# Mixture-of-experts stage: second product begun before the last transposes, a raw ring of eight weight units, splits freed by the first product, and output scaling moved into the next tile

## The edit

Four things are changed in the experts, and one in the loads ahead of them.

1. On PE, the first chunk of the second product (three matmuls) stands between the transposes of the next tile's rows and the transposes of the second half of `hs`. Before, the whole second product followed those. The wait for bank 7 and for the first half of `hT` moves with the chunk. PE also waits for each w1 unit on its own instead of for three.
2. The raw ring has eight slots. Slots 4 to 7 are a new buffer `late_raw`, laid over the part of `x` that the mixing layer has finished with; `hT` is laid over the rest of it. A load waits for the split of the same unit of the expert before. For expert 0, units 4 to 7 are now loaded while the last block of the mixing layer runs, before the last three stores of `mixed`.
3. ACT starts the splits of units 0 to 3 once the last tile's first product is done (`e_up`, started one higher), and waits for `y_done` only before units 4 and 5; then come relu, unit 6, and the rest of the tile as it was, with unit 7 at its end. DVE has units 0 to 3, then the scaling, units 4 and 5, the three keeps, and units 6 and 7.
4. The scaling and the store of a tile stand in the next tile; the last tile's come after the loop. For tile 0 there is a result of zeros in bank 7 (a new activation on ACT) which is scaled and stored to no row. POOL stores first and then gathers.

```diff
@@ -146,6 +146,10 @@
+        late_raw_stack = ExitStack()
+        late_raw = sb("late_raw", [P, RAW, UNIT], F32, late_raw_stack)
+        hT = sb("hT", [P, 2, NE, P], F32R, late_raw_stack)
+        late_raw_stack.close()
@@ -192,15 +196,15 @@
+        sb("behind_tail", [P, NT * DM + 2 * DC * BN + BLK * DM], F32, moe)
...
-        IX = sb("IX", [P, SLOTS + NT, 2], I32, moe)
+        IX = sb("IX", [P, SLOTS + NT + 1, 2], I32, moe)
...
-        hT = sb("hT", [P, 2, NE, P], F32R, moe)
...
@@ -592,13 +597,16 @@
+        def expert_slot(i):
+            return (raw if i < RAW else late_raw)[:, i % RAW, :]
         def split_hi(act, w, i):
-            act.copy(w[:, 0, i, :], raw[:, i % RAW, :]).then_inc(hi_split, 1)
+            act.copy(w[:, 0, i, :], expert_slot(i)).then_inc(hi_split, 1)
         def split_lo(dve, w, i):
-            dve.tensor_tensor(w[:, 1, i, :], raw[:, i % RAW, :], w[:, 0, i, :].bitcast(F32),
+            dve.tensor_tensor(w[:, 1, i, :], expert_slot(i), w[:, 0, i, :].bitcast(F32),
...
         def entry_hi(act, k):
@@ -829,11 +837,14 @@
+            link(dve.memset(IX[:, 0:1, 0], T))
+            link(dve.memset(IX[:, 0:1, 1], 0))
...
-            link(dve.tensor_scalar(IX[:, 0:SLOTS, 0], bank[4][:, 0:SLOTS], -1.0, float(T), ALU.mult, ALU.add))
-            dve.tensor_scalar(GI[:, 0:SLOTS], IX[:, 0:SLOTS, 0], float(T - 1), None, ALU.min).then_inc(gi_ready, 1)
-            link(dve.tensor_copy(IX[:, 0:SLOTS, 1].bitcast(F32), bank[4][:, SLOTS:2 * SLOTS]))
+            index = IX[:, 1:SLOTS + 1, 0]
+            link(dve.tensor_scalar(index, bank[4][:, 0:SLOTS], -1.0, float(T), ALU.mult, ALU.add))
+            dve.tensor_scalar(GI[:, 0:SLOTS], index, float(T - 1), None, ALU.min).then_inc(gi_ready, 1)
+            link(dve.tensor_copy(IX[:, 1:SLOTS + 1, 1].bitcast(F32), bank[4][:, SLOTS:2 * SLOTS]))
@@ -881,8 +892,13 @@
                         with eng.Fori(1, tiles) as j:
...
+        def last_expert(eng):
+            tiles = eng.value_load(table[0:1, E - 1:E], min_val=1, max_val=NT)
+            base = eng.value_load(table[0:1, 2 * E - 1:2 * E], min_val=0, max_val=NT + E - 2)
+            return tiles, base
         def experts_pe(pe):
-            for s_, c in ((hT_done, 2), (y_done, 1)):
+            for s_, c in ((hT_done, 2), (e_up, 1)):
@@ -919,41 +935,44 @@
-                def down(half):
-                    wait_loop(pe, hT_lo, 2 * g + half + 1 + 2)
-                    if half == 0:
-                        wait_loop(pe, y_scaled, g + 1)
-                    for c in range(half * NE // 2, (half + 1) * NE // 2):
+                def down(chunks):
+                    for c in chunks:
+                        if c == 0:
+                            wait_loop(pe, y_scaled, g + 1)
+                        if c % (NE // 2) == 0:
+                            wait_loop(pe, hT_lo, 2 * g + c // (NE // 2) + 1 + 2)
...
                         last = passes(pe, bank[7][:, :], [hT[:, a, c, :] for a in range(2)],
                                       [w[:, w_cols] for w in (hi_w, lo_w)], c == 0, c == NE - 1)
-                    if half:
-                        last.then_inc(y_done, 1)
-                own(0)
-                up(0, range(1))
-                own(1)
-                up(0, range(1, 2))
-                own(DC - 1)
-                up(0, range(2, DC))
+                        if c == NE - 1:
+                            last.then_inc(y_done, 1)
+                for c in range(DC):
+                    own(c)
+                    up(0, range(c, c + 1))
...
+                down(range(1))
...
-                down(0)
-                down(1)
+                down(range(1, NE))
...
         def expert_raw(eng, e, i):
-            wait_loop(eng, raw_in[i % RAW], 16 * (2 * e + i // RAW + 2 * UNITS // RAW + 1))
+            if i < RAW:
+                wait_loop(eng, raw_in[i], 16 * (e + 2 * UNITS // RAW + 1))
+            else:
+                wait_loop(eng, late_raw_in[i - RAW], 16 * (e + 1))
         def experts_act(act):
...
+            act.wait_ge(hi_split, 2 * UNITS + 1)
+            act.activation(bank[7][:, :], wbuf[0][:, 0, 0, 0:DM].bitcast(F32), ACT.Copy, scale=0.0).then_inc(y_done, 1)
...
@@ -980,23 +999,24 @@
+                wait_loop(act, e_up, 2 * g + 1, apart=act_passed)
+                for i in range(DC):
+                    unit(i)
...
-                unit(0)
-                unit(1)
+                unit(DC)
+                unit(DC + 1)
...
-                unit(2)
+                unit(DC + 2)
...
-                for i in range(3, UNITS):
-                    unit(i)
+                unit(DC + 3)
...
         def experts_dve(dve):
-            for s_, c in ((hT_lo, 2), (y_scaled, 1)):
-                dve.sem_inc(s_, c)
+            dve.sem_inc(hT_lo, 2)
...
             def keep_x(g):
@@ -1005,6 +1025,12 @@
+            def scale_y(g):
+                wait_loop(dve, y_out, 16 * (g + 1))
+                wait_loop(dve, y_done, g + 1)
+                dve.tensor_scalar(ys[:, :], bank[7][:, :], IX[:, bass.ds(g, 1), 1].bitcast(F32), None,
+                                  ALU.mult).then_inc(y_scaled, 1)
             def next_unit(e, par, i):
@@ -1018,19 +1044,20 @@
-                for i in range(3):
+                for i in range(DC):
...
+                scale_y(g)
+                unit(DC)
+                unit(DC + 1)
...
-                for i in range(3, UNITS):
-                    unit(i)
-                wait_loop(dve, y_out, 16 * (g + 1))
-                wait_loop(dve, y_done, g + 2)
-                dve.tensor_scalar(ys[:, :], bank[7][:, :], IX[:, bass.ds(g, 1), 1].bitcast(F32), None,
-                                  ALU.mult).then_inc(y_scaled, 1)
+                unit(DC + 2)
+                unit(DC + 3)
...
+            tiles, base = last_expert(dve)
+            scale_y(base + tiles)
         def dispatch(pool):
@@ -1063,21 +1090,24 @@
+            def store(g):
+                wait_loop(pool, y_out, 16 * (g + 1), apart=pool_passed)
+                pool.tensor_copy(give[:, :], IX[:, bass.ds(g, 1), 0]).then_inc(idx_step, 1)
+                wait_loop(pool, idx_step, 2 * g + 3)
+                wait_loop(pool, y_scaled, g + 1, apart=pool_passed)
+                pool.indirect_dma_start(out=out_rows, out_offset=bass.IndirectOffsetOnAxis(ap=give[:, 0:1], axis=0),
+                                        in_=ys[:, :], in_offset=None, bounds_check=T - 1, oob_is_err=False).then_inc(y_out, 16)
             def tile(g, par, unit, own):
+                store(g)
...
-                gather(g + 2, 2 * g + 3)
-                wait_loop(pool, y_out, 16 * (g + 1), apart=pool_passed)
-                pool.tensor_copy(give[:, :], IX[:, bass.ds(g, 1), 0]).then_inc(idx_step, 1)
-                wait_loop(pool, idx_step, 2 * g + 4)
-                wait_loop(pool, y_scaled, g + 2, apart=pool_passed)
-                pool.indirect_dma_start(out=out_rows, out_offset=bass.IndirectOffsetOnAxis(ap=give[:, 0:1], axis=0),
-                                        in_=ys[:, :], in_offset=None, bounds_check=T - 1, oob_is_err=False).then_inc(y_out, 16)
+                gather(g + 2, 2 * g + 4)
...
-            tiles = pool.value_load(table[0:1, E - 1:E], min_val=1, max_val=NT)
-            base = pool.value_load(table[0:1, 2 * E - 1:2 * E], min_val=0, max_val=NT + E - 2)
-            wait_loop(pool, y_out, 16 * (base + tiles + 1))
+            tiles, base = last_expert(pool)
+            store(base + tiles)
+            wait_loop(pool, y_out, 16 * (base + tiles + 2))
@@ -1134,25 +1164,32 @@
             def load_expert_unit(e, i):
-                wait_loop(sp, lo_split, UNITS * (e + 2) + i - RAW + 1)
...
-                    dst = raw[:, i % RAW:i % RAW + 1, :]
...
-                    dst = raw[:, i % RAW, :].rearrange("p (a n) -> p a n", a=2)
-                sp.dma_start(dst, src).then_inc(raw_in[i % RAW], 16)
-            for i in range(RAW):
-                load_expert_unit(0, i)
-            for j in range(NT):
+                dst = expert_slot(i).rearrange("p (a n) -> p a n", a=1 if i < UNITS // 2 else 2)
+                sp.dma_start(dst, src).then_inc(raw_in[i] if i < RAW else late_raw_in[i - RAW], 16)
+            def store_mixed(j):
...
+            for i in range(RAW):
+                sp.wait_ge(lo_split, 2 * UNITS - RAW + i + 1)
+                load_expert_unit(0, i)
+            for j in range(NT - BLK):
+                store_mixed(j)
+            sp.wait_ge(u2_out, 16 * (NT - BLK))
+            sp.wait_ge(lg_out, NB - 1)
             for i in range(RAW, UNITS):
...
+            for j in range(NT - BLK, NT):
+                store_mixed(j)
             with sp.Fori(1, E) as e:
                 for i in range(UNITS):
+                    wait_loop(sp, lo_split, UNITS * (e + 1) + i + 1)
```

3 lines of the change are left out of this document (2 added, 1 removed).

## The computation

```python
logits = x @ w_gate                    # [B=2, S=768, E=8], x is [2, 768, 512]
local_gate = sigmoid(x @ w_local)
e[b, s] = argmax(logits[b, s]) if s == 0 or local_gate[b, s] < 0.5 else e[b, s-1]
p = softmax(logits[b, s])
h = maximum(x[b, s] @ w1[e], 0)        # w1[e] is [512, 1024]
out[b, s] = p[e] * (h @ w2[e])         # w2[e] is [1024, 512]
```

## Baseline

| | us |
|---|---|
| median of 3 runs (lowest, highest) | 653.5 (652.47, 653.63) |
| the profiled execution: its own time | 656.84 |
| the profiled execution: span of the instructions | 654.6 |
| PE busy | 597.1 (91%) |
| PEld busy | 522.4 (80%) |
| DVE busy | 271.5 (41%) |
| ACT busy | 242.5 (37%) |
| POOL busy | 118.0 (18%) |
| granted TensorE clock, mean | 0.958 |

### Its profile

One profiled execution on the slowest core, in us unless ns is written; L12 is line 12 of the kernel. 1 busy time (PEld: TensorE's weight loads), 2 busy tenths in 40 slices (PEclk: granted clock), 3 DMA queues, 4 the chain that ended last, 5 costly groups with the idle time before them and its releaser, 6 DMA issues.

```text
span 654.6 us, 9497 instructions
## 1 busy us (share of the span) xinstructions
PE 597.1 (91%) x3238; PEld 522.4 (80%) x3239; DVE 271.5 (41%) x563; ACT 242.5 (37%) x400; POOL 118.0 (18%) x128
## 2 busy tenths in 40 slices
PE   2899998899999999999999999438799998999995
PEld 2899994698989989899989998336688786887884
DVE  5366665544331121212221112755647257475421
ACT  5688873333212011111111113306536356365321
POOL 7989820000000000000000000001111212112121
PEclk9899998899999999999999999657899998999998
DMA  7697523232110000100010000544857248574210
GB/s 271 254 324 277 192 78 128 70 127 96 66 52 29 1 1 0 50 1 0 1 47 3 0 1 1 178 144 131 282 196 230 99 142 279 191 247 163 90 43 24
DMA packets 24627, 73.78 MB, mean 113 GB/s; under 512 B 2784, under 2 KB 3312, under 8 KB 24593
## 3 DMA queue, kind: packets, MB, share of 16 engines
q1 hardware_dynamic: 21584, 65.37, 29.0%
q0 software_dynamic: 2592, 7.62, 3.6%
q10 hardware_dynamic: 416, 0.33, 0.2%
HBM read 67.02 MB, written 7.08 MB: 113 GB/s over the span
## 4 chain that ended last, share of the span: by engine, by line
PE 86%; DVE 4%; POOL 3%; DMA 2%; ACT 2%; issue 2%; POOLq 0%; DVEq 0%; ACTq 0%; SPq 0%
PE bank L456 64%; PE bank L1177 4%; PE bank L1189 3%; PE bank L1211 3%; PE bank L919 3%; PE bank L1210 2%; PE bank L500 2%; DMA raw<-in_w_dram 2%; PE bank L519 2%; ACT hs L974 1%; POOL bias L1426 1%; PE bank L528 1%; DVE wbuf L601 1%; PE bank L863 1%; POOL k_parts L1419 1%
## 5 line engine op out<-in xcount | busy, mean ns | idle before, releaser
L456 PE MATMUL bank<-uT,wbuf 128*128 128x384 f32 x768 | 144.9, 337 | 1.4 <-DVE uT L686 1.4
L456 PE MATMUL bank<-wbuf,hid 128*128 128x512 f32 x576 | 145.2, 396 | 0.0
L456 PEld LDWEIGHTS bank<-uT,wbuf 128*128 128x128 f32 x768 | 136.2, 188 | 7.1 <-DVE uT L686 1.8
L456 PEld LDWEIGHTS bank<-wbuf,hid 128*128 128x128 f32 x576 | 106.0, 188 | 20.6 <-issue 0.8
L721 DVE SCALAR_TENSOR_TENSOR hid<-bank,hid 128x384 fp32r<-128x384 f32 x64 | 35.7, 558 | 208.5 <-ACT hid L663 208.5
L663 ACT ACTIVATE hid<-bank 128x384 fp32r<-128x384 f32 x64 | 31.4, 491 | 226.3 <-PE bank L456 226.3
L456 PE MATMUL bank<-wbuf,xT 128*128 128x512 f32 x360 | 93.0, 409 | 1.7 <-DVE xT L1004 1.7
L601 DVE TENSOR_TENSOR wbuf<-raw,wbuf 128x1024 fp32r<-128x1024 f32 x64 | 75.4, 1221 | 25.9 <-ACT wbuf L597 25.7
L456 PE MATMUL bank<-wbuf,hT 128*128 128x512 f32 x360 | 85.9, 394 | 0.0
L456 PEld LDWEIGHTS bank<-wbuf,xT 128*128 128x128 f32 x360 | 69.7, 197 | 16.3 <-issue 2.1
L597 ACT CAST wbuf<-raw 128x1024 fp32r<-128x1024 f32 x64 | 64.5, 1048 | 43.9 <-DMA raw<-in_w_dram 22.2
(11 more groups left out here) (169 smaller groups left out, 563.4 us busy)
## 6 DMA issues: line engine op xcount, KB each, us to landing
raw<-in_w_dram SPq DMA_DIRECT2D x64, 512.0 KB, 4.6
raw<-in_w_ch_dram SPq DMA_DIRECT2D x16, 512.0 KB, 4.2
k_raw<-in_kT_dram SPq DMA_DIRECT2D x7, 960.0 KB, 4.9
vs<-in_vw_dram SPq DMA_DIRECT2D x8, 715.0 KB, 4.7
q_raw<-in_qT_dram SPq DMA_DIRECT2D x7, 768.0 KB, 7.6
mixed<-x SPq DMA_DIRECT2D x12, 256.0 KB, 2.1
k_raw<-in_kT_dram SPq DMA_DIRECT2D x1, 640.0 KB, 5.5
q_raw<-in_qT_dram SPq DMA_DIRECT2D x1, 512.0 KB, 6.3
```

Source lines behind the costliest of these rows:

```text
L456: last = pe.matmul(dst, lhs[a], rhs[b_], start=start and i == 0, stop=stop and i == 2)
```

## Measured

New time over old: 0.9836, so faster.

The changed kernel takes 643.05 us (median, 642.28 to 643.74 in 4 runs), the kernel before 653.57 (652.47 to 654.68, 4 runs). The ratio is 0.9836, with a 95% interval from 0.981 to 0.9862: the kernel is 1.6% faster, well clear of no change. The medians are 10.5 us apart, where 10.4 were forecast.

A forecast was written before the change was run, and what follows sets the result against it. PE, busy for 597.1 of 654.6 us, was taken as the bound. Gains over the tiles sum to 10.4 us, taking the profiled 656.84 to 646.4 and, from the median of 653.5, to 643.1 us; range 638.5 to 648.8.

The forecast's parts named there:

- The turns cost 0.46 each: On PE, turn x and turn h1 cost 0.46 like turn h0; a tile becomes 12.29, winning 0.45 in each of 15.
- The ring removes the stalls of tiles 1 and 7: Units load a whole burst ahead, so no wait for a load; waits of 3.38 and 2.82 on PE go.
- The moved scaling and store: Scaling and store in the next tile have room on DVE and POOL; nothing is charged.
- The lateness of burst tiles: DVE's `hT` half late: 0.25 in tile 0, 1.9 and 1.8 in tiles 1 and 7, 0.4 in 3, 6, 9, 11.
- the 2.03 of the reads of `table`: At each new expert, 2.03 us from the start of DVE's last operation to its next split, taken as it is.
- a sign of being wrong: Forecast wrong if DVE's first split of a burst comes well under 2.0 after its last operation.
- The sum: Tile 0 0.2, tile 1 3.5, tile 7 2.8, four burst tiles 0.2, eight plain tiles 3.6; together 10.4 us.
- DVE is in time: Rival: the reads of `table` hide, gain 13.6, so 639.9 us (637.6 with no lateness at all); chance 0.20.
- The clock falls: Rival: PE's granted clock falls after waits in tiles 1 and 7, costing 3.0, so 646.1 us; chance 0.12.
- The loads stay late: Rival: two bursts in a row ask for 16 units; tiles 1 and 7 win only 0.45, 648.5 us; chance 0.08.
- the turns don't get cheaper: Rival: a third break in PE's row of matmuls costs what the wait did, so 649.9 us; chance 0.07.
- DVE is held by POOL: Slower rival: splits wait for POOL's store, seven burst tiles lose 3.5 each, so 667.2 us; chance 0.05.

The follow-up runs named there:

- the last run: The changed kernel with the order of splits of before, keeping the ring of eight and the first chunk; measured 642.61 us.
- the run where the wait of tile 1 was 1.96: The changed kernel with the two register reads of `table` doubled on DVE alone; measured 653.35 us.

## Review

### Why the prediction was right, point by point

**The turns cost 0.46 each (right).** The seven plain tiles that have a period are at 12.26 to 12.30 where 12.29 was forecast, and the eighth, tile 14, is 0.45 shorter up to its scaling (12.66 instead of 13.11). That the changed profile has them only where nothing is late, and that the kernel without the chunk is back at 12.74, shows it.

**The ring removes the stalls of tiles 1 and 7 (right).** ACT waits for no load, the clock stays at 1.00. With the waits of a ring of four and all else changed, the kernel is slower than before. That eight slots do it with the old order of splits as well is shown by the last run; the other way round, the new order is no help without them. The moved scaling and store stand in every run that has the eight slots, so their own share, put at nothing, was not measured apart.

**The lateness of burst tiles (right in place and cause, wrong in sizes).** Its place is the wait before the chunk, its cause DVE's queue; the run with one split moved behind took all of it away. The sizes, as periods over 12.29:

| tile | 0 | 1 | 3 | 6 | 7 | 9 | 11 |
|---|---|---|---|---|---|---|---|
| forecast | 0.25 | 1.9 | 0.4 | 0.4 | 1.8 | 0.4 | 0.4 |
| measured | 0.34 | 1.0 | 0.6 | 0.3 | 1.2 | 0.3 | 0.5 |

The entries of tile 0 are those of the chunk alone (9.46 instead of 8.66 + 0.46). The term that was mis-sized is the 2.03 of the reads of `table` in tiles 1 and 7. It was read between a scaling and a split with nothing queued between them, and used where splits were queued. From the second split to the third it measured 1.14 in tile 1, no more than the split itself, and 1.29 in tile 7 (2.43 less 1.14): 0.9 and 0.7 less. (The expectation above that has 1.13 for both tiles holds for tile 1 only.) The prediction had named this as a sign of being wrong, a first split well under 2.0 after DVE's last operation, and in these two tiles it came true. In tile 7, 0.24 of the 1.2 lie ahead of turn h0 (+4.33 instead of +4.09), by ACT, where the working had 0.3; and the 1.8 should read 1.7 by its own terms (8.1 - 6.37). In the four others ACT's reads set the start of the burst (the run with ACT's reads doubled moved them by 1.1), so a figure near the forecast came out there, by way of ACT's first copy as the working had it.

**The sum.** For the 14 periods the working gave 9.9 (the last tile's 0.45 is not among them); 11.1 came: tile 1 gave 4.4 instead of 3.5, tile 7 3.4 instead of 2.8, the four burst tiles 0.06 instead of 0.2, tile 0 nothing instead of 0.2, and the seven plain tiles 3.2 as forecast. The medians moved by 10.5 and fit the forecast to 0.1, but the two profiled executions, 656.84 and 643.74, lie 13.1 apart. Of these, 1.1 came ahead of tile 0 and 0.5 behind the last scaling, neither by the change as far as any row shows. So the closeness of 643.05 to 643.1 is partly luck: over the stretch that the working describes it is 1.2 us off.

**The rivals.** "DVE is in time" was half right, by its mechanism (reads hide behind queued splits) and not by its result, since tiles 1 and 7 were still late. "The clock falls": it did not after waits of 0.77 and 0.66. The forecast 1.6 did not come in the changed kernel; after 1.53 in tile 7 of the run with the old order of splits the clock was 1.00 too, but it fell in the run where the wait of tile 1 was 1.96. "The loads stay late" and "the turns don't get cheaper" are refuted by the changed profile itself (no wait for a load, plain tiles at 12.28); the runs without the ring's lead and without the chunk show what either would have looked like. "DVE is held by POOL" is refuted in this direction: DVE's pairs of splits last 2.35 beside a store as without one, and moving the store moved no period. (That rival's own sum is 653.5 + 24.5 - 10.4 = 667.6, not 667.2.)

### What to carry to other kernels

When an operation is moved ahead to fill a gap, work out when its own operands come in the worst tile and not in the plain one: here 0.46 were there to be had in each tile. Against the kernel without the chunk the seven plain tiles won 3.2 in all, and the seven with a burst lost 1.2 together, by tiles 1 and 7 above all, to an engine that was 42% busy over the span. The remedy was one operation on that engine's list, moved behind the one that PE was waiting for. And compare stages by distances within the profile: the periods of plain tiles repeat within 0.1 us where whole executions of the kernel before lie between 650.6 and 656.6.
